# Attention's last steps: the rows of tiles 12 to 15 scaled and stored two a step instead of one

## The diff under test

One condition moves by one, so that group 12-15 (n = 4, shares given in step 19, 19 + 4 = 23) falls on the other side of it.

```diff
         for (first, n), (_, _, _, shares) in zip(GROUPS, ROUTE_AT):
             for b in range(n):
-                step = shares + 1 + (b if shares + n < STEPS else b // 2)
+                step = shares + 1 + (b if shares + n < STEPS - 1 else b // 2)
                 SCALE_IN.setdefault(step, []).append(first + b)
                 STORE_AFTER.setdefault(min(step + 1, STEPS - 1), []).append(first + b)
```

## The program it belongs to

```python
# 1. linear attention: r, k, v (4, 8, 768, 48), decay w and bonus u (8, 48)
for t in range(S):
    cur = einsum('bhd,bhe->bhde', u * k[t], v[t])
    y[t] = einsum('bhd,bhde->bhe', r[t], state + cur)
    state = w * state + einsum('bhd,bhe->bhde', k[t], v[t])
x = y.transpose(0, 2, 1, 3).reshape(3072, 384)
# 2. top-1 experts: 8 experts, w1 (8, 384, 1024), w2 (8, 1024, 384)
logits = x @ w_gate;  e = argmax(logits);  gate_w = softmax(logits)[e]
eom = sigmoid(x @ w_output_gate)
x = gate_w * eom[e] * (relu(x @ w1[e]) @ w2[e])
# 3. dense feed-forward: (384 -> 1536 -> 384)
out = (silu(x @ w_gate) * (x @ w_val)) @ w_out
```

## Baseline

| | |
|---|---|
| time, median of 3 runs | 821.73 us (820.93 to 823.61) |
| the profiled execution's own time, and its span | 818.62 us, 816.8 us |
| PE busy | 795.4 us (97%) |
| DVE busy | 462.2 us (57%) |
| ACT busy | 361.0 us (44%) |
| POOL busy | 510.1 us (62%) |
| the 24 indirect stores, POOL | 976/1008/1145 ns (min/median/max), first at 62.6 us, last at 145.8 us |
| scaling of one tile, ACT | 599/617/621 ns |
| load of the experts' first rows issued | 148.6 us |

### Its profile

The page is one execution under the profiler, slowest core; times in us unless marked ns, Lnnn a source line. Parts: engine busy times, 40 slices in busy tenths (PEclk is TensorE's granted clock), DMA queues, the critical chain, the costliest instruction groups (busy, mean ns, idle before and its releaser), DMA issues.

```text
span 816.8 us, 18513 instructions
## 1 busy us (share of the span) xinstructions
PE 795.4 (97%) x6804; PEld 720.1 (88%) x6804; DVE 462.2 (57%) x807; ACT 361.0 (44%) x713; POOL 510.1 (62%) x461
## 2 busy tenths in 40 slices
PE   6999998999999999999999999999999999999996
PEld 6888887989999999999888889988888998888896
DVE  7887888422222222245777768277767827776730
ACT  1555554134434443346444445354444535444431
POOL 5888776145555545564766654888665488866554
PEclk9999999899999999999999999999999999999999
DMA  8986772556546655542122211322211132222211
GB/s 174 204 192 141 158 159 80 162 159 180 142 131 181 165 141 148 147 119 37 59 67 71 67 59 59 125 80 90 73 59 58 59 126 84 91 68 59 59 40 67
DMA packets 166383, 88.61 MB, mean 108 GB/s; under 512 B 87589, under 2 KB 164005, under 8 KB 166309
## 3 DMA queue, kind: packets, MB, share of 16 engines
q1 hardware_dynamic: 163016, 77.83, 36.9%
q0 software_dynamic: 3072, 9.45, 3.1%
q10 hardware_dynamic: 221, 0.32, 0.1%
HBM read 72.99 MB, written 14.59 MB: 107 GB/s over the span
## 4 chain that ended last, share of the span: by engine, by line
PE 89%; DVE 3%; issue 2%; DMA 2%; POOL 2%; SPq 1%; ACT 1%; POOLq 0%; DVEq 0%
PE bank L1479 9%; PE bank L1477 9%; PE bank L1478 9%; PE y_banks L1535 5%; PE y_banks L1537 5%; PE y_banks L1536 5%; PE s_banks L1477 4%; PE s_banks L1478 4%; PE s_banks L1479 4%; PE bank L1535 4%; PE bank L1536 4%; PE bank L1537 4%; PE y_banks L1452 3%; PE s_banks L1416 3%; PE s_banks L1535 2%; PE s_banks L1537 2%
## 5 line engine op out<-in xcount | busy, mean ns | idle before, releaser
L646 POOL TENSOR_TENSOR w_lo<-raw,w_hi 128x768 fp32r<-128x768 f32 x64 | 118.3, 1849 | 116.6 <-ACT w_hi L1144 114.2
L1021 DVE SCALAR_TENSOR_TENSOR h_lo<-bank,h_hi 128x416 fp32r<-128x416 f32 x64 | 37.9, 592 | 140.4 <-ACT h_hi L1207 140.4
L709 POOL TENSOR_TENSOR wg_lo<-comb,wg_hi 128x512 fp32r<-128x512 f32 x36 | 50.8, 1411 | 79.4 <-ACT wg_hi L1229 79.4
L1207 ACT ACTIVATE h_hi<-bank 128x416 fp32r<-128x416 f32 x64 | 33.1, 518 | 127.7 <-PE bank L1479 127.7
L1479 PE MATMUL bank<-xT_hi,w_lo 128*128 (+1 forms) x192 | 67.7, 352 | 0.0
L1477 PE MATMUL bank<-xT_hi,w_hi 128*128 (+1 forms) x192 | 67.5, 352 | 0.0
L1478 PE MATMUL bank<-xT_lo,w_hi 128*128 (+1 forms) x192 | 67.1, 349 | 0.0
L1535 PE MATMUL y_banks<-xc,wg_hi 128*128 128x512 f32 x168 | 66.1, 394 | 0.1
L1537 PE MATMUL y_banks<-xc,wg_lo 128*128 128x512 f32 x168 | 66.0, 393 | 0.0
L1536 PE MATMUL y_banks<-xc,wg_hi 128*128 128x512 f32 x168 | 65.9, 392 | 0.0
L714 POOL TENSOR_TENSOR wg_lo<-raw_f,wg_hi 128x1152 fp32r<-128x1152 f32 x12 | 32.6, 2715 | 48.9 <-ACT wg_hi L1234 48.9
(11 more groups left out here) (259 smaller groups left out, 2295.1 us busy)
## 6 DMA issues: line engine op xcount, KB each, us to landing
raw<-in_moe_w_dram SPq DMA_DIRECT2D x128, 192.0 KB, 3.0
raw_f<-in_moe_w_val_dram SPq DMA_DIRECT2D x36, 192.0 KB, 2.6
raw_f<-in_moe_w_gate_dram SPq DMA_DIRECT2D x36, 192.0 KB, 2.8
raw_f<-in_moe_w_out_dram SPq DMA_DIRECT2D x36, 192.0 KB, 3.2
raw_f<-in_moe_w_out_dram SPq DMA_DIRECT2D x12, 576.0 KB, 4.0
x_sorted<-zeros SPq DMA_DIRECT2D x8, 625.6 KB
k_in<-in_k_dram SPq DMA_DIRECT2D x24, 192.0 KB, 3.0
r_in<-in_r_dram SPq DMA_DIRECT2D x24, 192.0 KB, 3.6
```

Of the source, the lines that this page charges most:

```text
L646: pool.tensor_tensor(w_lo[:, f, :], raw[:, f % RAW, 0:WC], w_hi[:, f, :].bitcast(F32), ALU.subtract).then_inc(w_split, 1)
L709: pool.tensor_tensor(wg_lo[s % 2][:, GATES * P:WG], flat(comb[:]), wg_hi[s % 2][:, GATES * P:WG].bitcast(F32), ALU.subtract).then_inc(f_lo ...
L1021: dve.scalar_tensor_tensor(h_lo[:, f % 4, :], bank[f % 2][:, 0:W], 0.0, h_hi[:, f % 4, :].bitcast(F32), ALU.max, ALU.subtract).then_inc(h_ ...
```

## On the chip

The edit hardly moved the run time (+0.32%).

The change takes 824.66 us in the median of 22 runs (822.77 to 827.06) against 821.62 us before (22 runs, 819.13 to 827.18). The ratio is 1.0032, 95% interval 1.0020 to 1.0043: 1.6 to 3.5 us slower. A second comparison, on other runs, gave 1.0025 (1.0005 to 1.0045): 825.36 us against 823.49, 1.87 us between the medians.

What follows compares the result with a forecast made beforehand. TensorE was taken to bound attention's last steps, held at one place by GpSimd's in-order stores ahead of k_pad. 1.28 + 0.89 - 0.34 = 1.83 us on 821.73 gave 823.6 us, range 821.9 to 825.6.

Steps and rivals of the forecast that it cites:

- The chain runs through GpSimd's stores and k_pad: Steps 21-22: the chain runs from tile 12's store at 121.39 us through step 22's k_pad into TensorE's transposes at 123.45.
- The first store holds TensorE 1.28 us: Tile 13's store, now ahead of step 22's k_pad, starts TensorE's transposes and all that follows there 1.28 us later.
- The second store, 0.89 us less 0.34 given back: Two stores precede step 23's k_pad: TensorE loses 0.89 us more; the wait before the ranks' matmuls gives back 0.34.
- ScalarE's bunched scalings are covered: ScalarE's second scaling ahead of the k copy costs nothing, as k_pad is late by more.
- The shorter backlog of stores brings nothing: Two stores fewer wait behind step 23, worth nothing: tile 20's store already waited 0.66 us for ScalarE's scaling.
- Everything behind the last step merely shifts, and the last four stores go back to back: After attention: the four last stores run back to back; last store, first load of rows and experts shift by 1.83 us.
- "No change": Outcome case for the whole kernel: 823.6 us expected, +0.22%, formally the same; chance 0.62.
- "slower": Outcome case that the change makes the whole kernel slower; chance 0.33.
- The way to slower that was named: Both added stores pass whole, 2.56 us, plus the scaling's 0.5 in the k copy: 3.1 us, 824.8 us.

## Looking back

### Why the prediction was mostly right, and what it left out

The main cause of the slowdown: the two moved stores stand ahead of k_pad in GpSimd's in-order stream, the first of them at the one place where TensorE already took k_pad the moment it was ready (end 123.42 us, transposes from 123.45), and TensorE waits for it 1.40 us in step 21 and 0.94 us in step 22. With all of the change's scalings and stores kept and only k_pad of steps 22 and 23 made ahead of the stores, the ratio to before is 0.9996 (0.9976 to 1.0017), where the change has 1.0032 (1.0020 to 1.0043).

- **The chain runs through GpSimd's stores and k_pad: right.** With a spare product of 1.0 us more on GpSimd ahead of each of the two k_pads the stretch from step 20's logits copy to the last x_out took 22.44 us against 20.56 in the change, and the ratio was 1.0058 (1.0033 to 1.0082).
- **The first store holds TensorE 1.28 us: right.** With that store alone added the stretch from step 20's logits copy to the last x_out grew by 1.27 us, and TensorE had one wait of 1.39 us.
- **The second store, 0.89 us less 0.34 given back: right, slightly small.** The forecast difference 0.89 - 0.34 = 0.55 us measured 0.63, and the hold itself 0.94. The 0.34 us wait ahead of the ranks' matmuls did vanish. The forecast sum of 1.83 us measured 1.90.
- **ScalarE's bunched scalings are covered: right.** With them alone, and the stores where they were, the stretch took 18.65 us against 18.66.
- **The shorter backlog of stores brings nothing: right.** With k_pad ahead of the stores the backlog was equally short, and from the last x_out to the last store it took 8.86 us against 8.65 before. Before, the store of tile 20 had already waited for its scaling.
- **Everything behind the last step merely shifts, and the last four stores go back to back: wrong in both profiles of the change.** The sum had no term for it. From the last x_out to the last store (the tail) it took 9.79 and 9.70 us in two profiles of the change, against 8.65 before: 1.05 to 1.14 us more. TensorE's granted clock there was 0.54 and 0.55, against 0.80, as it fell to its lower level, 1.2 GHz, within 1 us of the last x_out instead of 5 us behind it. The ranks of the last group came late, and tile 22's store waited 0.81 us for its slots. In the sum with 1.90 this makes 2.9 to 3.0 us, inside the measured 1.6 to 3.5. But 1.90 us alone, a ratio of 1.0023, lies inside it too and inside the second comparison's 1.0005 to 1.0045, so the times do not show that the typical launch pays for the tail.

So the forecast rise of 1.83 us stands against 3.04 us between the medians of the first comparison (22 launches of each) and 1.87 us in the second (12 of the change, 19 of before); the measured 824.66 us lies in the forecast range of 821.9 to 825.6. "No change" got 0.62 and "slower" 0.33; the measured rise is small, 0.32%, but its whole interval lies above zero. The way to slower that was named (nothing given back, the scaling's 0.5 us on top, 3.1 us in all) is not what happened: something was given back and the scaling cost nothing. That its 3.1 us lies next to the measured 3.04 is luck.

How firmly the clock's early fall is tied to the change: it stands in both of its profiles and in none of the six others (the kernel before, and five kernels made from the change by one further edit each). With the waits filled by spare matmuls it was away (tail 8.86 us), and with a first wait of 2.33 us a low stretch came right behind that wait, in the middle of the attention steps, with the tail short again. That fits waits of TensorE bringing the fall forward. It is not proven: the fill also lengthened the stretch ahead of the last x_out by 0.75 us.

The clock also differs between executions where no edit acts: five of the eight profiles have a stretch at 0.50 within 20 to 28 us, in code that all kernels share, and of the two profiles of the change itself one has it and the other has not. Nor do the mean clocks of whole launches show more low clock. By estimate, the 3.4 us by which the low stretch was longer (10.2 us against 6.8) at half clock would lower the mean of an 822 us launch by 0.002; in the second comparison the change's 12 launches have 0.9890 in the mean and the 19 of before 0.9892, each with a standard error of 0.0007. So chance is not excluded, and what decides where the low stretch lands stays open.

On these waits the Trainium skill, TensorE: Matmul & The Clock Gate, section "HAM oscillation — how this bites in real kernels", says that a matmul kernel that keeps waiting for its data loses clock as well as time, so that the matmuls behind a wait run cold. The trace with the spare product agrees in kind: its 2.33 us wait, which ended at 128.81 us, is followed by a granted clock of 0.86 from 128 to 130 us and 0.50 from 130 to 132. Behind the change's own waits of 1.40 and 0.94 us it is not so: the clock stayed at 1.00 until 142.0 us, 9.5 us after the second wait ended.

The store as the profile shows it is GpSimd's time and not the transfer's: 0.98 us, and in the chain of waits before the change the last one's transfer, 2.72 us, stands ahead of the next load. The Trainium skill, Perfetto Trace Analysis, section "DMA Instruction — SWDGE (GPSIMD)", says the same, that the interval ends when the descriptors are made and not when the data has moved; by that rule, too, it is the 1.28 us pitch on the engine that counts for k_pad. The start of that transfer in the chain:

```profile
144.56 0.98 POOL x_sorted L667
145.53 0.30 issue
145.84 2.72 DMA x_sorted<-x_out,slot_i
```

### What to carry to other kernels

On an engine that works in order, moving a job to an earlier step puts it ahead of everything that engine makes for that step. Before moving it, find on the chain of waits which of those products another engine takes the moment it is ready; here two jobs of 1.28 us cost 1.90 us, and making k_pad first cost nothing. Align two traces at the last event before the change acts before subtracting spans, and where a serial tail follows, compare the granted clock there too. One profile of each kernel is not enough to put a difference of clock down to the edit.

### What the runs showed of the hardware that was not expected

TensorE's lower clock lay in different places while the instructions of the tail were the same: a clock of 0.54 and 0.55 over a tail of 9.79 and 9.70 us in the change, 0.80 over 8.65 before. The eight spare matmuls, whose results nobody uses, between the last two ranks took 2.05 us after against 1.14 before, and the transposes of the last tile 0.87 against 0.52. In the five kernels made from the change, with a tail of 8.83 to 8.89 us, the low clock came 3.6 to 5.8 us after the last x_out and met only the last group's ranks or what follows them; their tail was at most 0.24 us longer than that of before. The low stretch itself lasted 6.8 us there and in the kernel before, and 10.2 us in both profiles of the change. A further one of 3.4 us, from 129.4 us on, stood behind the 2.33 us wait.
